# Attention turned by transposes, mask and logarithm in one product, value means in four quarters of columns, output weights in three parts

### What does this kernel compute?

```python
# attention: B, H, S, D = 2, 8, 768, 64; block 32, window 16
k_sum = k.reshape(B, H, nb, block, D).max(axis=3)
v_sum = v.reshape(B, H, nb, block, D).mean(axis=3)
scores_l = scale * q @ k.T, kept where |i - j| < window, else -1e9
scores_s = scale * q @ k_sum.T + log(block)
a = softmax(concat(scores_l, scores_s))
x = a @ concat(v, v_sum)               # heads joined: 1536 tokens x 512
# layer 1: w_gate, w_val 512 x 1536, w_out 1536 x 512
x = (silu(x @ w_gate) * (x @ w_val)) @ w_out
# layer 2: w_in 512 x 2048, w_out 2048 x 512; a has 4, b 2 coefficients
h = x @ w_in
g = (a0 + a1*h + a2*h**2 + a3*h**3) / (1 + |b0|*|h| + |b1|*h**2 + 1e-6)
out = g @ w_out
```

### What was edited?

A half of a tile is now two rows of a head (128 columns) and is turned by one fp32 transpose, so that one half of the partitions of the result holds even rows and the other odd ones; each is copied by itself. The mask's product takes a matrix `pick` whose rows beside the identity add the logarithm from further rows of the mask tile. The value means are summed from both rows of a tile by four matmuls of 128 columns, each into 32 partitions of its own, without GpSimd's addition. The second part of the gate and value weights is loaded within the loop, and the output weights of layer 1 come in three parts. The diff, cut:

```diff
-        ident_b = sb("ident_b", [P, P], BF16)
-        ones_b = sb("ones_b", [P, P], BF16)
+        pick = sb("pick", [P, P], BF16)
         masks = sb("masks", [P, 3, KEYS], BF16)
-        log_b = sb("log_b", [P, HP, NS], BF16)
         avg = sb("avg", [P, NTILE, NS])
...
-        def vs_bank(n):
-            return psum[:, bank_number(n), :]
+        def vs_part(n, j):
+            return psum[32 * j:32 * j + NS, bank_number(n), j * P:(j + 1) * P]
...
+        W1O_PARTS = [(0, 2), (2, 4), (4, FT1)]
...
-        WEIGHTS_BEHIND = [11, 14, 17]
+        WEIGHTS_BEHIND = [8, 11, 13, 16, 19]
...
+        def keys_copied(b, t, r):
+
+            if b:
+                return [(k_copied, 3 * NTILE + 2 * (NK * (b - 1) + 2 * t + r + 1))]
+            return [(k_copied, 3 * t + 2 + r)] + ([(k_odd_copied, t + 1)] if r else [])
+
+        def queries(n, i, a):
+
+            return q_T[a * D:(a + 1) * D, n % 2, :, i:TILE:2]
...
-                if n == 0:
-                    sp.dma_start(gv_raw[:, 0:KT, at], gate_cols[:, :, at]).then_inc(w1_in[0], 16)
-                elif n == 1:
-                    sp.dma_start(gv_raw[:, KT:2 * KT, at], val_cols[:, :, at]).then_inc(w1_in[0], 16)
-                else:
+                if n == 2:
                     sp.dma_start(coef[:, 0:4], coef_a.partition_broadcast(P)).then_inc(coef_in, 16)
                     sp.dma_start(coef[:, 4:6], coef_b.partition_broadcast(P)).then_inc(coef_in, 16)
+                elif n % 3 == 0:
+                    load_gate(n // 3)
+                else:
+                    load_val(n // 3)
...
-            load_part(1)
             sp.wait_ge(scores_ready, N_G)
-            sp.dma_start(w1o_slots[:, 0:2, :], out_rows[:, 0:2, :]).then_inc(w1o_in[0], 16)
-            sp.dma_start(w1o_slots[:, 2:FT1, :], out_rows[:, 2:FT1, :]).then_inc(w1o_in[1], 16)
+            for i, (lo, hi) in enumerate(W1O_PARTS):
+                sp.dma_start(w1o_slots[:, lo:hi, :], out_rows[:, lo:hi, :]).then_inc(w1o_in[i], 16)
             for i in range(2, W_PARTS):
-                load_part(i)
+                load_gate(i)
+                load_val(i)
...
+            nc.gpsimd.memset(pick[:], 1.0).then_inc(const_step, 1)
             nc.gpsimd.memset(masks[:], 0.0).then_inc(const_step, 1)
-            nc.gpsimd.memset(log_b[:], 0.0).then_inc(const_step, 1)
             nc.gpsimd.memset(avg[:], 1.0 / BLOCK).then_inc(const_step, 1)
-            pool.wait_ge(const_step, 5)
-            nc.gpsimd.affine_select(out=ident_b[:], in_=ident_b[:], compare_op=ALU.not_equal, fill=1.0, base=0,
-                                    pattern=[[-1, P]], channel_multiplier=1).then_inc(consts_ready, 1)
-            for i, c in enumerate(bf16_parts(float(np.log(BLOCK)))):
-
-                pool.wait_ge(consts_ready, 2 + i)
-                nc.gpsimd.memset(log_b[32 * i:32 * i + 1, :, :], c).then_inc(consts_ready, 1)
-            pool.wait_ge(consts_ready, 5)
-            steps = 5
+            steps = 4
...
+            for a in range(2):
+                m = pick[0:TQ, a * TQ:(a + 1) * TQ]
+                nc.gpsimd.affine_select(out=m, in_=m, compare_op=ALU.is_equal, fill=0.0, base=0,
+                                        pattern=[[-1, TQ]], channel_multiplier=1).then_inc(const_step, 1)
+                steps += 1
...
+            m = masks[:, :, TK:KEYS]
+            for i, c in enumerate(bf16_parts(float(np.log(BLOCK)))):
+
+                pool.wait_ge(const_step, steps)
+                nc.gpsimd.affine_select(out=m, in_=m, compare_op=ALU.not_equal, fill=c, base=-(TQ + i),
+                                        pattern=[[0, 3], [0, NS]], channel_multiplier=1).then_inc(const_step, 1)
+                steps += 1
+            pool.wait_ge(const_step, steps)
+            pool.sem_inc(consts_ready, 1)
...
-            for t in range(NTILE):
-                pair_values(0, t)
...
-                    if kind == "v" or r == 1:
+                    if kind == "v":
                         continue
                     act.wait_ge(qk_ready, turned[half] + 1)
                     bank = qk_bank(bank_of[half])
                     if kind == "k":
-                        nc.scalar.copy(kT[b % 2][:, :, t * TILE:(t + 1) * TILE:2], bank).then_inc(k_copied[0], 1)
+                        for i in range(2 if b or r == 0 else 1):
+                            nc.scalar.copy(kT[b % 2][r * D:(r + 1) * D, :, t * TILE + i:(t + 1) * TILE:2],
+                                           bank[i * D:(i + 1) * D]).then_inc(k_copied, 1)
                     else:
                         n = NTILE * b + t
                         if n >= 2:
                             act.wait_ge(scores_ready, GT * (n - 1))
-                        nc.scalar.mul(q_T[:, n % 2, :, 0:TILE:2], bank, SCALE).then_inc(q_copied[0], 1)
+                        nc.scalar.mul(queries(n, 0, r), bank[0:D], SCALE).then_inc(q_copied[0], 1)
...
-            act.wait_ge(w1o_in[1], 16)
             for j in range(1, FT1 // 2):
+                if j < len(W1O_PARTS):
+                    act.wait_ge(w1o_in[j], 16)
...
-                        nc.vector.tensor_scalar(q_T[:, n % 2, :, 1:TILE:2], qk_bank(bank_of[half]), SCALE, None,
+                        nc.vector.tensor_scalar(queries(n, 1, r), qk_bank(bank_of[half])[D:P], SCALE, None,
                                                 ALU.mult).then_inc(q_copied[1], 1)
...
+                    if kind == "k" and b == 0 and r == 1:
+                        dve.wait_ge(qk_ready, turned[half] + 1)
+                        nc.vector.tensor_copy(kT[0][r * D:(r + 1) * D, :, t * TILE + 1:(t + 1) * TILE:2],
+                                              qk_bank(bank_of[half])[D:P]).then_inc(k_odd_copied, 1)
                     if kind == "k" and r == 1:
-                        dve.wait_ge(qk_ready, turned[half] + 1)
-                        nc.vector.tensor_copy(kT[b % 2][:, :, t * TILE + 1:(t + 1) * TILE:2],
-                                              qk_bank(bank_of[half])).then_inc(k_copied[1], 1)
-                        for i in range(2):
-                            dve.wait_ge(*half_copied("k", b, t, i))
+                        for signal in keys_copied(b, t, 1):
+                            dve.wait_ge(*signal)
...
-                nc.vector.tensor_copy(v_win[TK:KEYS, g % VS, :], vs_bank(bank_of["v", b, 0, 0])[TK:KEYS]
-                                      ).then_inc(vsum_copied, 1)
+                for j in range(HP):
+                    nc.vector.tensor_copy(v_win[TK:KEYS, g % VS, j * P:(j + 1) * P], vs_part(bank_of["v", b, 0, 0], j)
+                                          ).then_inc(vsum_copied, 1)
...
-                    if r == 0:
-                        pe.wait_ge(v_paired, NTILE * b + t + 1)
-                        mm(vs_bank(n)[TK:KEYS], avg[:, t, :], slot[:, :, 0, :], start=(t == 0),
-                           stop=(t == NTILE - 1)).then_inc(v_summed, 1)
+
+                    for j in range(HP):
+                        last = mm(vs_part(n, j), avg[:, t, :], slot[:, 2 * j:2 * j + 2, r, :], start=(t + r == 0),
+                                  stop=(t == NTILE - 1 and r == 1))
+                    last.then_inc(v_summed, 1)
                     return
                 for h in range(HP):
-                    for a in range(2):
-                        last = mm(qk_bank(n)[a * D:(a + 1) * D, h, :], slot[:, 2 * h + a, r, :], ident[:],
-                                  start=(h == 0), stop=(h == HP - 1))
+
+                    last = tr(qk_bank(n)[:, h, :], slot[:, 2 * h + r].rearrange("p r d -> p (r d)"), ident[:])
                 last.then_inc(qk_ready, 1)
...
-                mm(bank[:, :, 0:KEYS], ident_b[:], masks[:, kind, :].unsqueeze(1).to_broadcast([P, HP, KEYS]),
+                mm(bank[:, :, 0:KEYS], pick[:], masks[:, kind, :].unsqueeze(1).to_broadcast([P, HP, KEYS]),
                    start=True, stop=False)
-                mm(bank[:, :, TK:KEYS], ones_b[:], log_b[:], start=False, stop=False)
```

More of the change, by code:

```diff
@@ L182, in attention_and_two_layers @@
         qk_ready = sem("qk_ready")
-        k_copied = [sem(f"k_copied{i}") for i in range(2)]
+        k_copied = sem("k_copied")
+        k_odd_copied = sem("k_odd_copied")
         k_summed = sem("k_summed")
         q_copied = [sem(f"q_copied{i}") for i in range(2)]
-        v_paired = sem("v_paired")
         v_summed = sem("v_summed")
@@ L200, in attention_and_two_layers @@
         w1_in = [sem(f"w1_in{i}") for i in range(W_PARTS)]
-        w1o_in = [sem(f"w1o_in{i}") for i in range(2)]
+        w1o_in = [sem(f"w1o_in{i}") for i in range(len(W1O_PARTS))]
         w2_in_s = sem("w2_in_s")
@@ L289, in nat_read @@
             kind, b, t = tile = tiles[m]
-            return (v_summed, NTILE * b + t + 1) if kind == "v" else (qk_ready, turned[(*tile, 1)] + 1)
-        def half_copied(kind, b, t, r):
-            return ({"k": k_copied, "q": q_copied}[kind][r], NTILE * b + t + 1)
```

(80 more changed lines are left out.)

### What did one profiled run look like?

One profiled execution on the slowest core, in us unless ns is written; L12 is line 12 of the kernel. 1 busy time (PEld: TensorE's weight loads), 2 busy tenths in 40 slices (PEclk: granted clock), 3 DMA queues, 4 the chain that ended last, 5 costly groups with the idle time before them and its releaser, 6 DMA issues.

```text
span 663.6 us, 10378 instructions
## 1 busy us (share of the span) xinstructions
PE 649.8 (98%) x3772; PEld 528.2 (80%) x3772; DVE 392.5 (59%) x601; ACT 345.9 (52%) x700; POOL 366.4 (55%) x305
## 2 busy tenths in 40 slices
PE   8999998999999999999999999999999999999997
PEld 5686776888888888888888887888888888888885
DVE  4577862222224222224222238999889888888885
ACT  2465572222223222223222238888787777887774
POOL 5436473344444444444444437777767777677763
PEclk9999999999999999999999999999999999999999
DMA  8867459500000000000000050000010000010001
GB/s 231 207 165 204 126 173 388 229 0 0 0 0 0 1 0 0 0 0 0 0 0 0 0 212 10 1 1 0 1 64 1 1 1 0 16 49 1 0 1 64
DMA packets 46950, 35.62 MB, mean 54 GB/s; under 512 B 19777, under 2 KB 38209, under 8 KB 46401
## 3 DMA queue, kind: packets, MB, share of 16 engines
q1 hardware_dynamic: 46912, 35.13, 17.0%
HBM read 31.98 MB, written 3.15 MB: 53 GB/s over the span
## 4 chain that ended last, share of the span: by engine, by line
PE 91%; DVE 4%; DMA 2%; ACT 1%; issue 1%; POOL 0%; SPq 0%; DVEq 0%; POOLq 0%; ACTq 0%
PE psum L1007 16%; PE psum L1009 16%; PE psum L1008 15%; PE psum L1083 6%; PE psum L1084 6%; PE psum L1085 6%; PE psum L980 5%; PE psum L982 5%; PE psum L981 5%; PE psum L925 3%; PE psum L947 3%; DMA raw<-in_moe_w_out 2%; PE psum L969 2%; PE psum L956 2%; PE psum L920 1%; PE psum L891 1%
## 5 line engine op out<-in xcount | busy, mean ns | idle before, releaser
L1007 PE MATMUL psum<-xh,w_in 128*128 128x512 f32 (+1 forms) x480 | 188.1, 392 | 3.9 <-POOL w_in L440 3.9
L1008 PE MATMUL psum<-xl,w_in 128*128 128x512 f32 (+1 forms) x480 | 187.3, 390 | 0.0
L1009 PE MATMUL psum<-xh,w_in 128*128 128x512 f32 (+1 forms) x480 | 187.3, 390 | 0.0
L440 POOL TENSOR_TENSOR w_o<-raw,w_o 128x512 fp32r<-128x512 f32 x84 | 108.5, 1292 | 116.6 <-ACT w_o L582 84.1
L789 DVE TENSOR_TENSOR arena<-psum,arena 128x512 f32<-128x512 f32 x36 | 24.9, 691 | 195.9 <-PE psum L1009 195.9
L440 POOL TENSOR_TENSOR w_in<-raw,w_in 128x1024 fp32r<-128x1024 f32 x36 | 86.2, 2394 | 77.1 <-ACT w_in L540 77.1
L1007 PEld LDWEIGHTS psum<-xh,w_in 128*128 128x128 f32 x480 | 90.5, 189 | 23.7 <-POOL w_in L440 3.9
L1009 PEld LDWEIGHTS psum<-xh,w_in 128*128 128x128 f32 x480 | 90.4, 188 | 19.0
L1008 PEld LDWEIGHTS psum<-xl,w_in 128*128 128x128 f32 x480 | 90.5, 189 | 18.7
L502 POOL TENSOR_TENSOR arena<-arena 128x512 f32<-128x512 f32 x48 | 62.3, 1298 | 44.2 <-ACT arena L654 44.2
L582 ACT CAST w_o<-raw 128x512 fp32r (+1 forms) x36 | 22.3, 623 | 122.9 <-PE psum L982 122.9
(11 more groups left out here) (88 smaller groups left out, 1052.0 us busy)
## 6 DMA issues: line engine op xcount, KB each, us to landing
arena<-in_v SPq DMA_DIRECT2D x24, 192.0 KB, 3.2
arena<-in_moe_w_in SPq DMA_DIRECT2D x1, 4096.0 KB, 20.2
raw<-in_moe_w_gate SPq DMA_DIRECT2D x3, 1024.0 KB, 6.4
raw<-in_moe_w_val SPq DMA_DIRECT2D x3, 1024.0 KB, 8.5
raw<-in_moe_w_out SPq DMA_DIRECT2D x1, 3072.0 KB, 11.0
out<-raw SPq DMA_DIRECT2D x12, 256.0 KB, 2.3
raw<-in_moe_w_out SPq DMA_DIRECT2D x1, 2560.0 KB, 15.9
arena<-in_k SPq DMA_DIRECT2D x4, 512.0 KB, 5.1
```

Of the source, the lines that this page charges most:

```text
L440: nc.gpsimd.tensor_tensor(dst[LO], src, dst[HI].bitcast(F32), ALU.subtract).then_inc(lo_done, 1)
L1007: mm(bank, wh, xh[:, m, tok], start=(m == 0), stop=False)
L1008: mm(bank, wh, xl[:, m, tok], start=False, stop=False)
L1009: last = mm(bank, wl, xh[:, m, tok], start=False, stop=(m == KT - 1))
```

### How fast was the old version?

| what | value |
|---|---|
| time, median of 3 | 667.22 us (665.68 to 667.32) |
| the profiled execution's own time, its span | 665.62 us, 663.6 us |
| TensorE busy over the span | 649.8 us, 98% |
| VectorE, ScalarE, GpSimd busy | 392.5, 345.9, 366.4 us |
| 60 to 80 us: TensorE, VectorE, ScalarE busy | 20.00, 15.69, 11.17 us |
| 80 to 100 us: TensorE busy, granted clock | 19.09 us, 1.00 |
| 100 to 120 us: TensorE busy, granted clock, DMA share | 17.00 us, 0.91, 1.05 |
| chain that ended last, TensorE's share | 91% |

### Faster or slower?

The kernel now needs 0.69% less time.

The changed kernel took 661.59 us (median of 7, 659.77 to 663.59) against 666.0 us for the kernel before (median of 7 too, the three of the table among them): a ratio of 0.9931, 95% interval 0.991 to 0.9951. That is 4.4 us faster; the forecast was 655 us, 12 us faster. The profiled execution took 662.75 us, its span is 660.8 us.

The account below looks back on a forecast made before the run. The prediction took TensorE to bound the attention stage, the first 92 us. From 667 us it took 7 us for attention and 5 us for the end of the stage, giving 655 us, range 647 to 662 us.

Parts of the forecast that it names:

- the end of the stage: End of the attention stage: gate weights' part 1 loaded earlier and output weights in three parts give 5 us back.
- The price of the slow matmuls: After TensorE's 3.9 us stand at the stage's end: a dozen matmuls at 0.43 us instead of 0.23 us, 2.4 us more.
- I count 7 us of the 15: Attention, first 92 us: of 15 us of TensorE work saved, 7 us reach the end, as ScalarE and VectorE get more copies.
- The 15 us: TensorE work saved in attention: turns 7.2 us, logarithm product 4.9 us, value means 2.9 us.
- The logarithm's product: Attention loop: the separate product for the logarithm goes, saving 4.9 us of TensorE.
- The turns: Half tiles of q or k: four fp32 transposes take 0.58 us instead of 0.88 us, 7.2 us for 24 turns.
- The value means: Two groups of 2.9 us on TensorE: four concurrent quarters of columns take an estimated half, 2.9 us less.
- ScalarE would limit the steps that turn keys: Second batch's keys: ScalarE makes all four copies per tile, 1.3 us in each of six steps, eating most of the gain.
- strongest way to slower: Added copies make TensorE stand between steps, the clock falls, some 20 us of loop work doubles: 675 us; slower 0.06.

### Why the prediction had the direction right and the size wrong

**The main cause.** The order and cut of the weight loads made the kernel faster, and the rewrite of attention gave nothing on the whole. With the loads alone put back, the changed kernel took 667.05 us, 1.0001 of the kernel before (0.999 to 1.0012); with them it took 661.59 us. The rewrite does save TensorE work, but TensorE then stands behind VectorE (it has nothing to do until VectorE is through), its granted clock falls to the lower level, and that eats the saving. With 22 idle matmuls (their result is not used) in two of these stands, and VectorE's work untouched, the same kernel took 658.07 us. One of the two long stands comes from copying the new value means: with the old ones in the changed kernel it took 657.97 us.

**Right in the mechanism, the end of the stage, forecast at 5 us.** The prediction read that ScalarE waits for a 2.5 MB piece of output weights before it cuts the next gate weights, that TensorE stands 3.9 us for that, and that it then runs slowly. The stretch from the twentieth step to the end is 4.2 us shorter. The wait is now 1.3 us, 2.6 us less. The price of the slow matmuls, 2.4 us for a dozen, was misread: the chain of the kernel before has six at 0.43 us instead of 0.23 us, behind a first one of 0.79 us that now takes 0.50 us, together 1.5 us. The first, the last slow one and the next of the kernel before:

```profile
113.98 0.79 PE psum L1007
...
116.91 0.43 PE psum L1007
117.33 0.24 PE psum L1008
```

**Wrong: "I count 7 us of the 15" in attention.** The prediction added up 15 us of saved TensorE work and let about half of it reach the end. It came to nothing: in the profiled executions ScalarE's copy of the twentieth step's output, which ends the plain loop, starts at 91.49 us instead of 90.12 us. There are three reasons.

- *The 15 us were 10.* The logarithm's product was priced by its busy time, 24 times 206 ns, 4.9 us. That is how long one takes from start to end, overlapping its neighbours. In the chain of the kernel before it has 0.04 us a step:

```profile
83.48 0.04 PE psum L942
83.52 0.97 PE psum L947 x16
```

  A product of zeros of the same size, put into the changed kernel, made a plain step 2.41 us instead of 2.37 us, again 0.04 us. So the term is 1.0 us. The Trainium skill (Trainium Kernel Development and Optimization, Performance Expectations) says that matmul busy time is a bad measure of how close a kernel is to its roofline, because matmuls are pipelined; 206 ns beside 0.04 us is the same for the price of one product. The Trainium skill (TensorE: Matmul & The Clock Gate, Back-to-back issue gap) gives columns over 2.4 GHz plus 2.5 ns for an isolated matmul at the full clock, an estimate of 42 ns for 96 columns, and says that streams with weight loads depart from it; the trace agrees with its 0.04 us. The turns were priced from the chain (0.88 us) and came out at 0.60 us instead of 0.58: 6.7 us for 24. The value means take 0.50 to 0.61 us a tile at the full clock instead of 0.92 to 0.98 us: some 2.2 us, not 2.9.

- *Of these 10 us, 3.5 can be had while the clock stays up.* With the idle matmuls the twentieth output copy starts at 86.65 us instead of 90.12 us. Most of the rest is waits: TensorE's for VectorE were 4.1 us in the first 125 us of the kernel before and are 9.2 us in the kernel with the idle matmuls. The early turns end 3.3 us sooner in the changed kernel, at 11.6 us, but the first scores start only 0.3 us sooner (14.98 us, before 15.24), since VectorE's copies and maxima last until 14.9 us. A step with a query turn is 3.06 us, not 3.29, where turn and plain step add up to 2.97: each now has a query copy of 0.69 us on VectorE ahead of the copy that TensorE waits for. The forecast that ScalarE would limit the steps that turn keys was right, but not that it would eat most of the gain: from 35 to 55 us the chain of the changed kernel runs mostly through ScalarE, as here, and yet the first eight steps got 3.3 us shorter.

```profile
39.58 0.62 ACT raw L527
40.22 1.15 ACT arena L550 x6
```

- *The clock took the 3.5 us back, and some more.* The prediction had named stands of TensorE with a falling clock as its strongest way to slower, at 675 us, and gave slower 0.06; it placed the falls between steps. Two falls came where TensorE stood about 3.3 us: for the copies and maxima behind the first turns, and for twelve small copies of the value means, 3.8 us from first to last where three copies had taken 1.9 us. The third came between 75 and 76 us, after shorter waits, the longest 1.1 us. Behind them the scores of a step take 1.79 us instead of 0.97. The small copies were left out of the sum; with the old value means in the changed kernel it took 657.97 us, 3.6 us less. The three copies of the kernel before:

```profile
22.09 1.93 DVE arena L767 x3
```

That it is the clock and not only the copies is shown by the executions of the unchanged code. Mean granted clock of an execution and its span:

| kernel | clock | spans, us |
|---|---|---|
| changed | 0.990 | 660.7, 660.7, 660.8 |
| changed | 0.992 | 659.3, 659.5 |
| changed | 0.995 | 657.9, 658.0 |
| with idle matmuls | 0.997 | 657.3 |
| with idle matmuls | 1.000 | 655.9, 656.0, 656.1 |

The Trainium skill (TensorE: Matmul & The Clock Gate, Loop structure matters more than you think) says that matmuls kept back to back stay at the full clock and that a long wait between them loses it; its example waits for a transfer, here it was VectorE, and 0.50 behind stands of 3.3 us agrees. The Trainium skill (TensorE: Matmul & The Clock Gate, Part 4: PE-mode transpose) says that the full clock doesn't engage for transposes. No run here shows transposes alone. With matmuls with the identity as turns again, the clock still fell behind a stand of 2.9 us for the value means (0.72 from 24 to 27 us), and with transposes and idle matmuls it stayed at 1.00, so a fall needs no turn by transposes; that they had a part in the first fall is not excluded.

**Open.** How much of the value copies' price is their own time. With the idle matmuls in place, putting the old value means back gained 0.5 us, which the intervals don't separate from nothing; in the profiled executions of these two kernels, both at a clock of 1.00, the twentieth output copy starts 0.9 us earlier with the old ones (85.74 us against 86.65). Open too is when a fall costs time: with the old turns put back the mean clock of five executions lay between 0.997 and 1.000, and their spans of 660.6 to 661.2 us don't follow it. And no run says which half of the change of the loads earned the 4.2 us, the earlier loading or the cut into three.

### What carries over to other kernels?

Price a short matmul by its piece in the chain of waits, not by its mean duration. Before TensorE work is cut, look at what the next engine in line is doing in that stretch: if it is as busy, the saving turns into a stand, and a stand can cost the clock as well; filling two of 3.3 us with idle matmuls gave back 3.5 us here. When several changes go in together, put back one at a time: here the new order and cut of the weight loads was the whole gain, and the new value means cost 3.6 us.

### What was not expected of the hardware?

- The same stand doesn't always cost the clock. In the profile of the kernel with the product of zeros TensorE was busy 0.03 us from 12 to 15 us (0.02 us in the changed kernel), and 15 to 21 us ran at 1.00, not at 0.50; the clock fell to 0.50 only behind the next stand. That fits the spread of the changed kernel's spans, 657.9 to 660.8 us at mean clocks of 0.995 to 0.990; that its faster executions differ by just this is not shown.
- A copy from PSUM costs the same for 64 partitions as for 128 (621 and 624 ns on ScalarE, 0.70 and 0.69 us on VectorE, 512 columns), and a quarter of the columns costs far more than a quarter of the time: 0.29 us for 24x128 against 0.69 us for 24x512.
